# Zero products between the first attention groups, four early products, and joined attention visits

### What is the reference?

```python
# q, k, v: (4, 8, 768, 64); mem_k, mem_v: (4, 8, 8, 64)
for c in range(nc):
    ...
    k_full = np.concatenate([mem_k, k_ctx], axis=2)
    v_full = np.concatenate([mem_v, v_ctx], axis=2)
    scores = scale * np.matmul(q_c, k_full.transpose(0, 1, 3, 2))
    scores = scores - np.max(scores, axis=-1, keepdims=True)
    a = np.exp(scores)
    a = a / (np.sum(a, axis=-1, keepdims=True) + 1e-09)
    out[:, :, c_start:c_end] = np.matmul(a, v_full)
# x: (3072, 512); w_in: (512, 2048); w_out: (2048, 512)
h = x @ w_in                                  # first block
x = (h * np.clip(h + 3.0, 0.0, 6.0) / 6.0) @ w_out
h = x @ w_in                                  # second block, own weights
out = np.maximum(0.01 * h, h) @ w_out
```

### Which lines change?

A block of zeros is written into a part of w_lo that is not in use yet, and TensorE multiplies 512 columns of it into PSUM bank 2 in ten matmuls ahead of the first scores, three after each of the first two, and five in each of the groups 0 to 7 of batch 0. Products (0, 1), (0, 2), (1, 1) and (1, 2) of the up-projection (chunk, op) move into the groups 8 to 11; their operand splits, one copy to s1 and one sum move along, and the copies of blocks 1 and 2 wait for the first six groups only. The first loads are reordered, with qk ahead of v. In batches 1 to 3 a visit now has the scores of one group, the transpose of the group two before it and the product with V of the group three before it, with 20/7 slots from one visit to the next. The copy of the transposed probabilities waits for the product with V of the group before.

```diff
 BEND = {11: 4, 22: 10, 12: 12, 21: 13}
 GATE = {11: 5, 22: 11, 12: 13, 21: 14}
 LEFT_BLOCKS = (22, 11, 12, 21)
+EARLY = {8: (0, 1), 9: (0, 2), 10: (1, 1), 11: (1, 2)}
+WARM_COLS = 512
 G_FIRST, G_EVERY = 178, 4
...
     return None
-U_AT = {jo: n for n, jo in enumerate(filter(None, map(product, range(U_SLOTS))))}
+U_ORDER = list(filter(None, map(product, range(U_SLOTS))))
+U_ORDERS = (sorted(U_ORDER, key=lambda jo: jo not in EARLY.values()), U_ORDER)
+U_AT = [{jo: n for n, jo in enumerate(order)} for order in U_ORDERS]
 G_AT = {jb: n for n, jb in enumerate((at(s, GATE[blk]), blk) for s in range(U_SLOTS) for blk in LEFT_BLOCKS
                                      if at(s, GATE[blk]) is not None)}
...
 D_AT = {unit: n for n, unit in enumerate(UNITS)}
 ND = len(UNITS)
 RING = 7
-assert ND % RING == 0 and UP == len(U_AT) and len(G_AT) == 4 * NJ
+assert ND % RING == 0 and UP == len(U_ORDER) and len(G_AT) == 4 * NJ
 GPS = 12
-STAGES = [("S", 0), ("S", 1)]
-for _i in range(GPS):
-    STAGES += [("A", _i), ("V", _i)]
-STAGE_SLOT = {st: 3 + (8 * n) // 5 for n, st in enumerate(STAGES)}
-for _i in range(2, GPS):
-    STAGE_SLOT["S", _i] = STAGE_SLOT["V", _i - 2]
+def visit(j):
+
+    return 3 + (20 * j) // 7
+
+
+STAGE_SLOT = {(kind, i): visit(i + ahead) for i in range(GPS) for kind, ahead in (("S", 0), ("A", 2), ("V", 3))}
 ALONE = 2 + 4
...
         ps = ctx.enter_context(nc.psum_tensor("ps", [P, 8, 512], F32))
+        warm_cols = w_lo[:, CH - 1, 1:3, :].rearrange("p a b -> p (a b)")
+        warm_zeroed = sem("warm_zeroed")
         half_set = sem("half_set")
         ident_zeroed = sem("ident_zeroed")
         ident_ready = sem("ident_ready")
...
         T_BASE = {("U", 0): 0, ("D", 0): 16, ("U", 1): 80, ("D", 1): 96}
         def u_count(m, J, op):
-            return m * UP + U_AT[J, op] + 1
+            return m * UP + U_AT[m][J, op] + 1
         def d_count(m, b, op, u):
             return m * ND + D_AT[b, op, u] + 1
...
                     store_y(m, b, 21)
             load_qk(0)
+            load_qk(1)
+            load_qk(2)
             load_v(0)
-            load_qk(1)
-            load_v(1)
-            load_raw(sp, 0, 0)
-            for n in range(2, 9):
+            for n in range(3, 9):
                 load_qk(n)
-                load_v(n)
-                if n == 5:
+                load_v(n - 2)
+                if n == 4:
+                    load_raw(sp, 0, 0)
+                if n == 6:
                     load_raw(sp, 0, 1)
+            load_v(7)
+            load_v(8)
             for n in range(9, GPS):
                 load_qk(n)
                 load_v(n)
...
                         n += 1
                 last.then_inc(u_done, 1)
+            def warm(count):
+                for _ in range(count):
+                    nc.tensor.matmul(ps[:, 2, 0:WARM_COLS], w_lo[:, CH - 1, 0, 0:P], warm_cols, start=True, stop=True,
+                                     skip_group_check=True)
+
             def up(m):
                 for s in range(U_SLOTS):
-                    if product(s):
+                    if product(s) and not (m == 0 and product(s) in EARLY.values()):
                         u_product(m, *product(s))
                     if m == 0:
-                        for kind, n in stages_at(s, 0, "SA"):
-                            if kind == "A":
-                                turn(n)
-                            elif n % GPS < 2:
-                                scores(n)
+                        for _, n in stages_at(s, 0, "A"):
+                            turn(n)
                         for _, n in stages_at(s, 0, "V"):
                             mix(n)
-                            if n % GPS + 2 < GPS:
-                                scores(n + 2)
+                        for _, n in stages_at(s, 0, "S"):
+                            scores(n)
             def d_waits(m, b, op):
                 if op == 2:
...
                                                     stop=(c == CH - 1 and i == 2), skip_group_check=True)
                 last.then_inc(d_done, 1)
-            for n in range(3):
-                scores(n)
+            pe.wait_ge(warm_zeroed, 1)
+            warm(10)
+            scores(0)
+            warm(3)
+            scores(1)
+            warm(3)
+            scores(2)
             for n in range(GPS):
                 turn(n)
                 if n + 3 < GPS:
                     scores(n + 3)
+                if n < min(EARLY):
+                    warm(5)
                 mix(n)
+                if n in EARLY:
+                    u_product(0, *EARLY[n])
             for m in range(2):
                 up(m)
                 for n in range(ND):
...
             def turned(n):
                 act.wait_ge(probs_turned, n + 1)
+                if n:
+                    act.wait_ge(mixed, n)
                 nc.scalar.copy(probs_T[:].rearrange("p a b -> p (a b)"), ps[0:KEYS, TURN_BANK, :]).then_inc(
                     probs_T_ready, 1)
...
                     act.wait_ge(d_done, ND - RING + O_SLOT[op] + 1)
                 if op in T_OF:
                     act.wait_ge(t_made, t_count_u(m, b, T_OF[op]))
+                elif m == 0 and b == 0:
+                    act.wait_ge(x_done, GPS // 2)
+                    act.wait_ge(scored, 3 + ALONE)
                 elif m == 0:
                     act.wait_ge(x_done, GPS * (b + 1))
                 else:
...
                     if m == 0:
                         for _, n in stages_at(s, 1, "A"):
                             turned(n)
-                    if at(s, SNAP1) is not None:
+                    if at(s, SNAP1) is not None and (m == 1 or s > SNAP1):
                         snap1(m, at(s, SNAP1))
                     if at(s, SNAP5) is not None:
                         snap5(m, at(s, SNAP5))
...
                     high_2(0, n // 8)
                 if n in (6, 10):
                     high_S(0, n // 10)
-            high_u(0, 0, 1)
-            high_u(0, 0, 2)
+                if n in (6, 7):
+                    high_u(0, 0, n - 5)
+                if n == 10:
+                    snap1(0, 0)
             for m in range(2):
                 up(m)
                 down(m)
...
             def up(m):
                 for s in range(U_SLOTS):
                     for blk, offset in ((22, SUM22), (11, SUM11), (12, SUM12)):
-                        if at(s, offset) is not None:
+                        if at(s, offset) is not None and (m == 1 or s > SUM11):
                             sum_block(m, at(s, offset), blk)
                     for blk in LEFT_BLOCKS:
                         if at(s, GATE[blk]) is not None:
...
                         if i == 4:
                             low_S(2, 0)
+            nc.vector.memset(w_lo[:, CH - 1, 0:3, :].bitcast(F32), 0.0).then_inc(warm_zeroed, 1)
             nc.vector.memset(half[:], 0.5).then_inc(half_set, 1)
             centre(0)
             centre(1)
...
                 if n in (5, 9):
                     low_01(0, n // 9)
                     low_2(0, n // 9)
+                if n in (7, 8):
+                    low_u(0, 0, n - 6)
+                if n == 11:
+                    sum_block(0, 0, 11)
                 if n in (7, 11):
                     low_S(0, n // 11)
             make_t(0, 0, 0)
-            low_u(0, 0, 1)
             make_t(0, 0, 1)
-            low_u(0, 0, 2)
             make_t(0, 0, 2)
             for m in range(2):
                 up(m)
```

### What did one profiled run look like?

One profiled execution on the slowest core, in us unless ns is written; L12 is line 12 of the kernel. 1 busy time (PEld: TensorE's weight loads), 2 busy tenths in 40 slices (PEclk: granted clock), 3 DMA queues, 4 the chain that ended last, 5 costly groups with the idle time before them and its releaser, 6 DMA issues.

```text
span 1109.4 us, 18731 instructions
## 1 busy us (share of the span) xinstructions
PE 1066.8 (96%) x7104; PEld 1036.2 (93%) x7104; DVE 856.0 (77%) x1307; ACT 540.1 (49%) x898; POOL 114.5 (10%) x134
## 2 busy tenths in 40 slices
PE   6889999999999899999999899999999899999998
PEld 5669989989999899999999899999999899999998
DVE  5789987787788995867777798575698976859593
ACT  2447765565567744444444454243355444444441
POOL 1122200000014410000000241000125100000000
PEclk9999999999999999999999899999999899999999
DMA  8436635535347736252522362434368352524301
GB/s 215 126 94 196 190 117 159 186 116 156 121 142 249 235 129 201 71 195 90 185 87 86 116 207 98 171 115 171 131 204 273 136 185 86 193 92 162 124 29 43
DMA packets 90632, 163.19 MB, mean 147 GB/s; under 512 B 8528, under 2 KB 74064, under 8 KB 90032
## 3 DMA queue, kind: packets, MB, share of 16 engines
q1 hardware_dynamic: 86512, 147.32, 40.7%
q10 hardware_dynamic: 4032, 14.68, 4.1%
HBM read 99.06 MB, written 62.91 MB: 146 GB/s over the span
## 4 chain that ended last, share of the span: by engine, by line
PE 84%; DVE 8%; DMA 3%; issue 2%; ACT 2%; POOL 0%; SPq 0%; ACTq 0%; DVEq 0%; POOLq 0%
PE ps L602 42%; PE ps L541 34%; PE ps L478 3%; PE ps L501 3%; PE ps L490 2%; DMA w_raw<-in_w_down 2%; DVE o_lo L885 2%; DVE s L922 1%; DVE g L929 1%; DMA first_qk<-in_qk_t 1%; DVE o_lo L891 1%; DVE w_lo L855 1%; DVE w_lo L866 0%; DVE x L881 0%; ACT w_hi L654 0%
## 5 line engine op out<-in xcount | busy, mean ns | idle before, releaser
L541 PE MATMUL ps<-o_hi,w_hi 128*128 128x384 f32 x896 | 313.4, 350 | 17.6 <-DVE s L922 8.0
L541 PE MATMUL ps<-o_hi,w_lo 128*128 128x384 f32 x896 | 304.4, 340 | 0.0
L541 PE MATMUL ps<-o_lo,w_hi 128*128 128x384 f32 x896 | 303.9, 339 | 0.0
L602 PE MATMUL ps<-o_hi,w_hi 128*128 128x384 f32 x896 | 300.8, 336 | 0.0
L602 PE MATMUL ps<-o_lo,w_hi 128*128 128x384 f32 x896 | 300.8, 336 | 0.0
L602 PE MATMUL ps<-o_hi,w_lo 128*128 128x384 f32 x896 | 300.6, 335 | 0.0
L891 DVE TENSOR_TENSOR o_lo<-G,o_hi 128x768 fp32r<-128x768 f32 x224 | 213.7, 965 | 108.9 <-ACT o_hi L686 108.7
L686 ACT CAST o_hi<-G 128x768 fp32r<-128x768 f32 x224 | 187.5, 838 | 220.6 <-PE ps L602 197.8
L541 PEld LDWEIGHTS ps<-o_hi,w_hi 128*128 128x128 f32 x896 | 171.1, 191 | 26.6 <-issue 11.2
L541 PEld LDWEIGHTS ps<-o_lo,w_hi 128*128 128x128 f32 x896 | 171.7, 192 | 0.0
L541 PEld LDWEIGHTS ps<-o_hi,w_lo 128*128 128x128 f32 x896 | 171.3, 191 | 0.0
(11 more groups left out here) (61 smaller groups left out, 1035.0 us busy)
## 6 DMA issues: line engine op xcount, KB each, us to landing
g_dram<-g SPq DMA_DIRECT2D x256, 192.0 KB, 2.1
G<-g_dram SPq DMA_DIRECT2D x128, 384.0 KB, 4.4
qk<-in_qk_t SPq DMA_DIRECT2D x42, 330.0 KB
w_raw<-in_w_down ACTq DMA_DIRECT2D x16, 512.0 KB, 5.1
v_win<-in_v_w SPq DMA_DIRECT2D x42, 192.0 KB, 4.2
w_raw<-in_w_up ACTq DMA_DIRECT2D x12, 512.0 KB, 3.7
x<-d SPq DMA_DIRECT2D x16, 384.0 KB, 2.3
x<-x SPq DMA_DIRECT2D x4, 1536.0 KB, 7.2
```

The costliest lines, as they stand in the source:

```text
L541: last = nc.tensor.matmul(ps[:, u_bank(J, op), 0:TH], wt, ot, start=(n == 0 and op in (1, 2, 5)), stop=(n == 5), skip_group_check=True)
L602: last = nc.tensor.matmul(ps[:, banks.start + e, 0:TH], wt, ot, start=(fresh and c == 0 and i == 0), stop=(c == CH - 1 and i == 2), skip_g ...
```

### What were the times without the change?

| | |
|---|---|
| median of 3 runs | 1107.72 us (1105.01 to 1109.73) |
| the profiled execution's own time, its span | 1111.19 us, 1109.4 us |
| TensorE busy | 1066.8 us (96%) |
| VectorE busy | 856.0 us (77%) |
| ScalarE busy | 540.1 us (49%) |
| mean granted clock | 0.991 |
| chain that ended last | PE 84%, DVE 8%, DMA 3%, issue 2%, ACT 2% |
| scores, transposes and products with V (L478, L490, L501) in that chain | 3%, 2%, 3% |

### Did it help?

Faster: a run takes 0.82% less time than it did.

The median went from 1107.72 us to 1098.31 us (1096.78 to 1103.08). The ratio is 0.9918, with a 95% interval of 0.9899 to 0.9938: faster by 0.8%. The profiled execution took 1096.78 us, with a span of 1095.0 us. It is the quickest of its kernel, and that of before (1111.19 us) one of the slowest, so the two traces lie 14.4 us apart where the medians lie 9.4 us apart: what is read off two traces can be up to 5 us too large.

A forecast was written before the change was run, and what follows sets the result against it. The prediction took TensorE at half speed as the bound. Its gains of 6 + 9 - 2 + 5 = 18 us, less 6 us for VectorE, plus 2 us for joined visits, made 14 us: 1094 us, range 1084 to 1106 us.

The forecast's parts named there:

- The term for fewer changes between kinds of work (2 us): In batches 1 to 3, joined visits spare switches between products and attention, about 0.1 us each, 2 us together.
- The term for the level of TensorE in the groups (6 us): In batch 0, zeros lift TensorE to 2.4 GHz; a group costs 2.9 us, not 3.35; twelve groups end 6 us earlier.
- The term for the four early products (9 - 2 us): Four products of 2.26 us leave the stretch behind the groups, 9 us, less 2 us more waiting for longer differences.
- The term for the level behind the groups (5 us): The remaining stretch to 82 us, at half speed before, gives back up to 5 us by the higher clock.
- The 6 us taken off for VectorE: Behind the groups, VectorE, busy 8.63 to 9.68 of 10 us, cannot follow much faster, so 6 us less gain.
- The rival: Zeros do not hold the upper level between groups, five cost 2.3 us in eight groups; near 1114 us; slower: chance 0.07.

### Why was the prediction right in its number and wrong in its reasons?

The forecast was 1094 us, within 1084 to 1106; measured were 1098.31 us. A gain of 14 us was forecast, and 9.4 us came. But 12 of those 14 us were put down to the zeros and the four early products, and 2 us to the joined visits. The runs turn this round: zeros, early products and the order of the loads gave about 1.5 us, and the joined visits 7.1 us by themselves. That the number fell into the range was luck. (A slot is the place of one product in the order of the up-projection. A joined visit is one place that has the scores of a group, the transpose of the group two before it and the product with V of the group three before it. The lower and the upper level are TensorE's clock at 1.2 and 2.4 GHz.)

**The main cause.** Most of the gain comes from the longer distance, in slots, between the first scores of a batch of attention and its first transpose. In the kernel before, the scores of a batch's first group stand in slot 3 and its transpose in slot 6, with only three products between, and the scores of the second group one slot behind the first, in the same PSUM bank. TensorE's timeline of the kernel before at the start of batch 2 (in brackets the idle time before, and its releaser):

```profile
157.92 0.88 PE L478 MATMUL ps<-qk 66*64 66x96 f32 x16 [0.60 <-DVE probs L835]
...
162.86 0.64 PE L490 MATMUL ps<-ident,probs 128*96 128x128 f32 x4 [1.77 <-DVE probs L849]
```

The second scores wait 0.60 us for VectorE to take the first ones out of the bank, and the transpose waits 1.77 us for the normalisation. The same place of the changed kernel, where the scores stand in slots 3 and 5 and the transpose in slot 8:

```profile
146.56 0.88 PE L487 MATMUL ps<-qk 66*64 66x96 f32 x16
149.67 0.88 PE L487 MATMUL ps<-qk 66*64 66x96 f32 x16
153.73 0.60 PE L499 MATMUL ps<-ident,probs 128*96 128x128 f32 x4
```

No wait is left. Moving nothing but the first two scores of each batch from slots 3 and 4 to 1 and 3, in the kernel before, took it from 1107.31 to 1100.64 us (ratio 0.9938). The joined visits alone took it to 1100.19 us (0.9931). The whole change without the joined visits took 1107.08 us against 1108.62 us (0.9986, interval to 1.0). So about 7 of the 9.4 us are this distance, and about 1.5 us, hardly clear of noise, are left for zeros, early products and the order of the loads together; the 0.9 us between is within the intervals. Neither the early products nor the loads were run by themselves. The forecast did not look for the waits behind this: 7.2 us of idle TensorE inside the up-projection, which it took as set by TensorE and VectorE.

**Where the 7 us arise.** Batches 2 and 3 give 0.60 + 1.77 us each, 4.7 us together. From 120 to 300 us TensorE waits for nothing any more in the traces with the two slots moved, with the joined visits alone and with the whole change, and it waits 4.7 us in the kernel before and in the changed kernel with the visits as before. About 2 us are left for batch 1, as the difference to 6.7 us. The sum of TensorE's waits does not account for them: it waits 2.5 us in that batch before and 2.5 us with the two slots moved, and 4.3 us with the visits alone. The traces show a larger lead there, 4.9 us at the ninth gate activation (95.7 us with the two slots moved against 100.6 us before), but these two executions lie 11.7 us apart where the medians lie 6.7 us apart. TensorE reached the upper level at about 70.5 us with the two slots moved, against 82.5 us before, which may be part of it. With the visits alone it reached it at 62.7 us, and the ninth activation came at 95.07 us, only 0.6 us sooner. What makes the gain of batch 1 stays open.

**The term for fewer changes between kinds of work (2 us) was nothing that shows.** A round of three products, a transpose, a product with V and scores takes 5.07 us before (from the scores at 271.38 us to those at 276.45 us) and 5.06 us after (251.97 to 257.03 us). Moving two slots, which spares no change of work, gives what the visits give, within 0.5 us of the medians; the intervals are some 2 us wide to each side.

**The term for the level of TensorE in the groups (6 us) came to nothing, and the step that failed is the one that set 2.9 us per group.** The forecast had a group at 1.7 us at the upper level and 1.2 us for five zeros, in place of 3.35 us; twelve times the difference is 5.4 us, which it took as 6. The zeros do lift the level at once, but five of them take 1.36 us, not 1.2 us, and scores, transpose and product with V take 1.99 us, not 1.7 us. Sum 3.35 us, as before. What the upper level gives, the zeros that hold it take. Without any zeros the changed kernel ran at the lower level, also 3.35 us per group, and took 1098.76 us, ratio 0.9912 beside the 0.9918 with them. Nor do the zeros reach the early products: the last ones stand in group 7, TensorE is then idle for 2.88 us, and the first early product takes 2.22 us at the lower level and the second 1.25 us at the upper one. Without zeros it is the same, the first at the lower level and the second at the upper one. Behind 31 us the group is not set by TensorE anyway: with and without zeros group 8's transpose starts within 0.9 us of the same time, behind the weight and operand splits that ScalarE and VectorE have in their queues. The chain of the changed kernel shows them one behind the other:

```profile
35.76 1.05 ACT w_hi L676
36.81 0.74 ACT o_hi L699
...
37.58 0.96 DVE o_lo L912
38.54 1.14 DVE w_lo L887
...
40.81 0.83 DVE probs_first L876
```

**The term for the four early products (9 - 2 us) is the most mis-sized.** The forecast had their 9 us leave the stretch behind the groups, less 2 us for the longer differences. Two of them, at 59 to 63.5 us before, stood where the next product was not ready: op 6, the third kind of block product, needs three subtractions on x and a split. With these two gone, TensorE stands idle in their place, 4.5 us in the changed kernel:

```profile
54.70 0.96 DVE t L900
55.66 1.41 DVE x L902
...
57.10 1.37 DVE t L905
...
58.49 0.84 ACT o_hi L699
...
59.36 1.50 DVE o_lo L912 x2
```

So the product of op 6 came at 64.93 us before, and at 60.76 us after; but with the visits as before it came at 63.73 us, with the same program up to there, and without zeros at 62.64 us. The lead at that point is 1.2 to 4.2 us by execution, not the 13 us that 6 + 9 - 2 us made. Part of the spread is the level: it fell at 42 to 43 us in both kernels with zeros, and the second early product found it up again in the changed kernel (48.17 us) and only the third (54.10 us) with the visits as before.

**The term for the level behind the groups (5 us) gave nothing that shows, and VectorE, which the prediction named as the limit there, is the likely reason.** The level fell in the 4.5 us of idle time: granted clock 0.50 from 60 to 70 us. Keeping it up with 15 more zeros in that gap brought the next product back to the upper level and gave nothing, 1099.03 us, ratio 0.9916: VectorE is busy 9.8 of 10 us there, TensorE waited 1.54 us for it, and the level fell again. The 6 us taken off for VectorE were right in kind.

**The rival: a slow way exists, but its mechanism was not caught in a trace.** The prediction said that zeros which do not hold the upper level would cost time. With five per group they held it as long as they stood. With two per group the traced execution ran at the lower level from its first matmul to about 59 us, a group cost 4.70 us, and the median was 1106.70 us: 0.58% (6.4 us) above the changed kernel by the ratios, 8.4 us by the medians, for leaving out 24 of 56 zero products. There two zeros took 1.16 us at the lower level (21.08 to 22.24 us), but the level had not risen even behind the sixteen zeros ahead of the groups, which both kernels have. In six of the twelve executions (1106.30 to 1107.31 us) the mean granted clock was 0.966 to 0.970, against 0.990 in the traced one, which suggests a level that rose and fell again; none of them has a trace. The Trainium skill (TensorE: Matmul & The Clock Gate, What's actually happening) says that the moment at which the clock is released varies between runs of one kernel. The traces agree: ten zeros with the same program up to there raised the level before the first scores in the changed kernel and not with two zeros per group.

### What carries over to other kernels?

When small dependent work is woven into a stream of matmuls, look at the first element of each batch: the steady rounds may be covered while the first transpose waits, and the wait returns with every batch. Here two slot numbers were enough (1107.31 to 1100.64 us), far cheaper than raising TensorE's clock with work that has to be paid for; multiply out the filler's own time before counting on the clock. A product moved out of a stretch gives nothing if it was covering the wait of the one behind it. And compare two traces only after looking where their executions lie among the others: here the two traces of before and after showed 14.4 us for a gain of 9.4 us.

### What was not expected of the hardware?

The granted clock reads 1.00 from the start of the kernel before, though its matmuls of 384 columns start 0.32 us apart until about 82 us and 0.17 us after. In the changed kernel the column shows 0.50 from 60 to 70 us, with the same 0.32 us between matmuls. So in these traces the column did not show the lower level at which an execution begins; only the durations of the matmuls did. The mean granted clock of 0.991 of the kernel before leaves that stretch out too.

Ten zero products raised the level before the first scores in the changed kernel (0.88 us for the sixteen matmuls of scores), and the same ten did not in the traced execution with two zeros per group (1.55 us), though TensorE's program is the same up to there.
